# Top-k attention, gated block and routed experts in one kernel: the order of work in the first search slots, and the signals of the last expert

### What does this kernel compute?

```python
scores = scale * np.matmul(q, k.transpose(0, 1, 3, 2))          # q, k, v: 2 x 8 x 576 x 64
kth = np.partition(scores, -32, axis=-1)[..., -32:-31]
scores = np.where(scores >= kth, scores, -1e9)
attn = softmax(scores) @ v                                      # rows: 1152 x 512
xn = x / np.sqrt(np.mean(x * x, -1) + 1e-6) * rms_g
x = (silu(xn @ w_gate) * (xn @ w_val)) @ w_out                  # 512 -> 1536 -> 512
idx = np.argmax(x @ gate2, axis=1)                              # 8 experts, 288 places each
h = np.maximum(disp[e] @ w1[e], 0)                              # disp: the rows by expert, 512 -> 1024
y = h @ w2[e]                                                   # 1024 -> 512
out[i] = prob[i] * y[idx[i], pos[i]]                            # rows past the places stay zero
```

### What was edited?

`EARLY` sets the products of `bridge` in each of the first four search slots: 10, 3, 3, 3 before, 10, 1, 2, 3 now; the group behind the values of the first pair goes from 2 to 1. In the slots 1 to 3 ScalarE does `out_columns` and both `marks` at the end of the slot and no longer at the start of the next; in slots 2 and 3 they now stand ahead of the weight splits (`dense(n, GAMMA)`). GpSimd does its weight pieces of slot 3 ahead of `divide`. At the end TensorE signals `y_half` after the four transposes of the first half of the last expert's rows, and ScalarE's last `rows_back` waits for that signal alone. SyncE loads the count ahead of its waits for the stores, and GpSimd's own waits for them are gone.

```diff
--- before.py
+++ after.py
@@ -38,7 +38,7 @@
 ALPHA, BETA, GAMMA, MARKS = 0, 1, 2, 3
 
 START = (4, 2, 1)
-EARLY = (10, 3)
+EARLY = (10, 1, 2, 3)
 AWAKE = (1, 2)
 
 XA, XB = -4, -3
@@ -221,7 +221,7 @@
             "first_spots chosen out_full out_copied picked ranked_set lneg_set spot_base lexp_set gate_step row_ready seen_set dispatched last_dispatched most_set "
 
             "meta_in xs_in0 xs_in1 w1_a w1_b w2_a w2_b xt_half xt_done xt_act xt_vec h_done h_act h_vec "
-            "yt_done yt_act yt_vec y_done y_act y_vec stored00 stored01 stored10 stored11 "
+            "yt_done yt_act yt_vec y_half y_done y_act y_vec stored00 stored01 stored10 stored11 "
 
             "o_w o_x o_xt o_xtc o_h o_hc o_yt o_ytc o_y o_yc o_st o_free").split()
         s = {n: sem(n) for n in names}
@@ -407,11 +407,12 @@
             with sp.Fori(1, E // 2) as i:
                 refill(i * 2, 0)
                 refill(i * 2 + 1, 1)
+            sp.wait_ge(s["most_set"], 1)
+            over = sp.value_load(most[0:1, 0:1], min_val=0, max_val=N)
+
             for j in range(2):
                 for par in range(2):
                     sp.wait_ge(stored[j][par], 8 * E)
-            sp.wait_ge(s["most_set"], 1)
-            over = sp.value_load(most[0:1, 0:1], min_val=0, max_val=N)
             with sp.If(over > MAIN):
                 with sp.Fori(0, E) as e:
 
@@ -786,7 +787,7 @@
                         pe.wait_ge(s["k_acted"], KC - 1)
                         if g > 1:
                             pe.wait_ge(s["k1_copied"], min(2 * g - 2, KC))
-                        bridge(EARLY[g > 0])
+                        bridge(EARLY[g])
                     early = n - FIRST + 1 if n in (FIRST, FIRST + 1) else None
                     if early:
                         first_block((wg_hi, wg_lo), early, blk[1])
@@ -840,7 +841,7 @@
                     if g < HP - 1:
                         if g > 0:
                             pe.wait_ge(s["k1_copied"], min(2 * g, KC))
-                        bridge(2)
+                        bridge(2 if g > 0 else 1)
                 turn_first_rows(n)
 
             first_rows(2)
@@ -902,6 +903,8 @@
                 for j in range(2):
                     for c in range(CD):
                         last = tr(ps[0:SLOT, 6 + j, c * P:(c + 1) * P], yT[:, c, j * SLOT:(j + 1) * SLOT], ident[:])
+                    if j == 0 and isinstance(e, int) and e == E - 1:
+                        last.then_inc(s["y_half"], 1)
                 last.then_inc(s["y_done"], 1)
 
 
@@ -1162,11 +1165,10 @@
                     if t == 0:
                         value_block(0, 0)
                 elif n <= HP:
-                    if g > 0:
-                        out_columns(g - 1)
-                    if here:
+                    if g == 0:
                         marks(g, 0)
                         marks(g, 1)
+                    if here:
                         probs(g, 0)
                     score_rows(n + 1, 0)
                     if here:
@@ -1189,7 +1191,14 @@
 
                             act.wait_ge(s["k_turned"], KC + i + 1)
                             keys(1, i, blk[i % 2]).then_inc(s["k1_copied"], 1)
-                    dense(n, GAMMA)
+                    if n == 1:
+                        dense(n, GAMMA)
+                    if 0 < n < HP:
+                        out_columns(g)
+                        marks(n, 0)
+                        marks(n, 1)
+                    if n != 1:
+                        dense(n, GAMMA)
                 else:
                     if 0 <= g - 1 < NG:
                         out_columns(g - 1)
@@ -1256,7 +1265,10 @@
                     slots(e + 1, 1 - par)
 
             def rows_back(e, par, later=True):
-                act.wait_ge(s["y_done"], e + 1)
+                if isinstance(e, int) and e == E - 1:
+                    act.wait_ge(s["y_half"], 1)
+                else:
+                    act.wait_ge(s["y_done"], e + 1)
 
                 if isinstance(e, int) and e == 0:
                     act.wait_ge(s["meta_in"], 32)
@@ -1597,9 +1609,9 @@
                     norm_last(t)
                 if t is not None:
                     rms(t)
+                dense(n, ALPHA)
                 if n == HP - 1:
                     divide(0, 0, 0, H - 2)
-                dense(n, ALPHA)
                 dense(n, BETA)
                 dense(n, GAMMA)
                 t = due(n, GAMMA, XA)
@@ -1633,9 +1645,6 @@
                                           ys_all[0][0:REST, 0, :], None, bounds_check=N - 1, oob_is_err=False).then_inc(s["o_st"], 16)
                     pool.wait_ge(s["o_st"], 16 * (e + 1))
                     pool.sem_inc(s["o_free"], 1)
-            for j in range(2):
-                for par in range(2):
-                    pool.wait_ge(stored[j][par], 8 * E)
 
 
 def kernel(**inputs):
```

### Where does the old version spend its time?

One profiled execution on the slowest core, in us unless ns is written; L12 is line 12 of the kernel. 1 busy time (PEld: TensorE's weight loads), 2 busy tenths in 40 slices (PEclk: granted clock), 3 DMA queues, 4 the chain that ended last, 5 costly groups with the idle time before them and its releaser, 6 DMA issues.

```text
span 634.0 us, 11147 instructions
## 1 busy us (share of the span) xinstructions
PE 609.9 (96%) x3935; PEld 469.1 (74%) x3935; DVE 411.4 (65%) x912; ACT 329.5 (52%) x713; POOL 265.9 (42%) x375
## 2 busy tenths in 40 slices
PE   7789899999999999999999999999999999999994
PEld 5466665766766766766766766757589999999994
DVE  4999999999898997998998998902011111011110
ACT  4777877767767766767767757744110111111110
POOL 1877874374365464563654654552310110011101
PEclk9899999999999999999999999999999999999998
DMA  9999800000000000000000000000596686766501
GB/s 240 214 328 383 235 19 0 18 18 2 18 18 1 19 18 2 17 18 2 18 17 2 2 18 1 2 17 1 204 391 217 238 295 207 266 227 227 172 4 37
DMA packets 55182, 65.45 MB, mean 103 GB/s; under 512 B 32282, under 2 KB 32282, under 8 KB 55132
## 3 DMA queue, kind: packets, MB, share of 16 engines
q1 hardware_dynamic: 53388, 60.05, 29.2%
q0 software_dynamic: 1744, 4.76, 2.0%
HBM read 52.89 MB, written 12.30 MB: 103 GB/s over the span
## 4 chain that ended last, share of the span: by engine, by line
PE 85%; DVE 4%; DMA 3%; ACT 2%; POOL 2%; issue 2%; SPq 1%; POOLq 0%; DVEq 0%; ACTq 0%
PE ps L578 13%; PE ps L893 12%; PE ps L876 12%; PE ps L530 7%; PE ps L537 7%; PE ps L531 7%; PE ps L511 6%; PE ps L484 5%; PE ps L495 5%; PE ps L469 4%; DMA q_space<-in_q 2%; PE ps L593 2%; DVE w_top L1406 1%; DVE m L1402 1%; DMA w_loads<-in_moe_w_gate 1%
## 5 line engine op out<-in xcount | busy, mean ns | idle before, releaser
L1595 POOL TENSOR_TENSOR s_ring<-s_ring,z_pair 128x576 f32<-128x576 f32 x72 | 100.9, 1422 | 65.4 <-ACT z_pair L1087 65.4
L1406 DVE MATCH_REPLACE8 w_top<-m,w_top 128x576 f32<-128x576 f32 x144 | 105.8, 743 | 0.0
L1402 DVE MAX8 m<-w_top 128x8 f32<-128x576 f32 x144 | 101.6, 747 | 0.0
L578 PE MATMUL ps<-wo_space,hid 128*128 128x512 f32 x216 | 100.5, 593 | 0.0
L530 PE MATMUL ps<-w_parts,x_hi 128*128 128x512 f32 x196 | 81.7, 417 | 0.0
L531 PE MATMUL ps<-w_parts,x_hi 128*128 128x512 f32 x196 | 77.4, 395 | 0.0
L1620 POOL DMA_INDIRECT out_rows<-arena,s_ring x16 | 15.1, 943 | 145.6 <-DVE arena L1430 143.1
L893 PE MATMUL ps<-arena,w_loads 128*128 128x168 f32 x512 | 75.9, 307 | 0.0
L876 PE MATMUL ps<-arena,w_loads 128*128 128x168 f32 x512 | 74.4, 306 | 0.0
L876 PEld LDWEIGHTS ps<-arena,w_loads 128*128 128x128 f32 x512 | 73.3, 190 | 0.3 <-ACT arena L952 0.2
L893 PEld LDWEIGHTS ps<-arena,w_loads 128*128 128x128 f32 x512 | 73.2, 190 | 0.1
(11 more groups left out here) (143 smaller groups left out, 914.5 us busy)
## 6 DMA issues: line engine op xcount, KB each, us to landing
w_loads<-in_moe_w SPq DMA_DIRECT2D x16, 2048.0 KB, 9.0
dispatched_rows<-drow SPq DMA_DIRECT2D x18, 260.0 KB, 8.1
w_loads<-in_moe_w_gate SPq DMA_DIRECT2D x3, 1024.0 KB, 7.5
w_loads<-in_moe_w_val SPq DMA_DIRECT2D x3, 1024.0 KB, 9.8
wo_space<-in_moe_w_out SPq DMA_DIRECT2D x1, 3072.0 KB, 13.4
arena<-dispatched_rows SPq DMA_DIRECT2D x8, 341.2 KB
out_rows<-drow SPq DMA_DIRECT2D x9, 256.0 KB, 5.8
q_space<-in_q SPq DMA_DIRECT2D x8, 256.0 KB, 3.3
```

Of the source, the lines that this page charges most:

```text
L578: last = mm(out_bank(t), hid[:, c * P:(c + 1) * P], wo_s[:, c, :], start=(c == 0), stop=(c == CF - 1))
L1402: vec.max(m8[:, 2 * (n % 2) + a, i, :], w_top[:, a, :]).then_inc(s["top_step"], 1)
L1406: vec.match_replace(w_top[:, a, :], m8[:, 2 * (n % 2) + a, i, :], w_top[:, a, :], NEG).then_inc(s["top_step"], 1)
L1595: gp.tensor_tensor(row, row, z_pair[:, a, :], ALU.subtract).then_inc(s["lowered"], 1)
```

### How long did it take before?

| | |
|---|---|
| median of 3 runs | 636.25 us (635.13 to 636.54) |
| the profiled execution: its own time | 635.77 us |
| its span | 634.0 us |
| busy: PE / PEld / DVE / ACT / POOL | 609.9 / 469.1 / 411.4 / 329.5 / 265.9 us |
| 15 to 30 us: PE / DVE busy, clock | 10.99 / 15.00 of 15 us, 0.90 |
| 28 to 31 us: PE / DVE busy, clock | 3.00 / 3.00 of 3 us, 0.58 |
| 30 to 45 us: PE / DVE busy, clock | 14.10 / 15.00 of 15 us, 0.98 |
| 45 to 60 us: PE / DVE busy, clock | 13.80 / 15.00 of 15 us, 1.00 |
| 60 to 80 us: PE / DVE busy, clock | 17.72 / 19.22 of 20 us, 1.00 |
| 100 to 440 us: PE / DVE busy, clock | 338.83 / 294.66 of 340 us, 1.00 |
| 620 to 634 us: PE / DVE busy, clock | 5.03 / 1.25 of 14 us, 0.78 |

### Did it help?

The edit hardly moved the run time (-0.44%).

The kernel after takes 633.54 us (median of 6, 632.63 to 633.91), beside it the kernel before 636.37 us (median of 6, 635.13 to 636.60). The ratio is 0.9956, 95% interval 0.9943 to 0.9969: about 2.8 us faster, 2.0 to 3.6.

The account below looks back on a forecast made before the run. VectorE was taken to bound the kernel ahead of the first tile, TensorE from about 100 us on. Terms 0.5 + 0.5 + 0.8 = 1.8 us off 636.25 gave 634.45, say 634.5 us, between 633.4 and 635.8.

Parts of the forecast that it names:

- its three terms: 0.5 us from VectorE's early wait, 0.5 us from ScalarE's earlier signal, 0.8 us from SyncE's earlier load at the end.
- about 0.8 us from SyncE's load of the count: At the end, last store waited for until 631.4, check at 632.3; loading ahead of the wait saves about 0.8 us.
- 0.5 us for VectorE's wait at the first tile's low part: In the search, VectorE's 0.54 us wait for x_hi goes, and about 0.5 us of it reaches TensorE.
- the copies would run about 0.8 us sooner: Behind the search, fewer keep-awake products, earlier clips and a later weight subtraction let copies run about 0.8 us sooner.
- The new order on ScalarE and GpSimd: In the search slots, clips ahead of the weight split and the later weight subtraction help copies run about 0.8 us sooner.
- The signal to ScalarE after four of the last eight transposes: At the end, ScalarE starts scaling its half about 0.5 us sooner, and both stores move with it.
- The feared other side, a clock that stays low and a late search,: In the search, low clock delays scores; VectorE waits about 1 us in three slots: about 638 us; slower: 0.07.

### Why was the prediction right or wrong?

The time lay within the range (633.54 us, forecast 634.5, 633.4 to 635.8), the gain was 2.8 us where 1.8 was forecast, and one of its three terms was given to the wrong cause. That the total came out within the range is in part luck: the prediction had no term for taking away GpSimd's own waits, and these brought what it had put down to SyncE's load.

**The main cause of the measured outcome** is at the end, on GpSimd: its closing DRAIN started only behind its own four waits for the stores. It took 2.12 us there and was over at 633.7, the last of all engines, and the span ended at 634.0. With those waits removed the end of the span comes 4.08 us behind the start of the last store and no longer 5.46, 1.38 us of the 2.8. With nothing else changed the kernel took 0.9982 (0.9971 to 0.9992) of the time before, 1.1 us, and the time from the last transposes to the end of the span fell by 1.30 us. The second cause, of about the same size, is early: products that only keep TensorE awake stood ahead of useful transposes in its order. With fewer of them and the new order on ScalarE and GpSimd, and the end as before, the kernel took 0.9977 (0.9966 to 0.9988), about 1.5 us less; with the fewer products alone 0.9989 (0.9979 to 0.9999), about 0.7 us. The earlier signal to ScalarE, after the first half of the last transposes, added 0.42 us by its trace. Together 1.1 + 1.5 + 0.4 = 3.0 us, inside the 2.0 to 3.6 that was measured; the 1.82 us that the end gained in the trace leave 1.0 us of the 2.8 for the early part.

**The step that failed: about 0.8 us from SyncE's load of the count, moved ahead of its wait for the stores.** It was read from SyncE alone: its wait for the last store was over at 631.4 and its check of the count came at 632.3. But SyncE was not last. It reached its own DRAIN at 632.5 and stood there for more than 1 us, until GpSimd's DRAIN was over at 633.7. With the load moved alone the kernel took 0.9999 (0.9986 to 1.0011) of the time before, an interval that 0.8 us still fits, but its trace leaves no such gain: SyncE was done at 631.1, GpSimd's DRAIN began then, and the end came 5.44 us behind the last store's start as against 5.46. Beside the other two edits of the end the moved load has at most 0.1 us left (9.37 - 1.30 - 0.42 = 7.65 us by the separate runs, 7.55 in the kernel after). The gain of the end came out near the forecast sum (1.82 us measured, 0.5 + 0.8 = 1.3 forecast) with the wrong edit credited.

**The term that was mis-sized: 0.5 us for VectorE's wait at the first tile's low part.** The mechanism held: VectorE was busy without a gap up to there, and the shorter work of the others was hidden, except for this one wait. The forecast that the copies would run about 0.8 us sooner held too: x_hi, the high part from which VectorE makes the low part `x_lo`, starts 0.18 us behind the slot's first maximum (58.62 - 58.44) and no longer 1.08 us (59.21 - 58.13). But the size of the wait was that of a single trace. In five traces with the old numbers of products the wait was between 0.2 and 1.4 us. One more VectorE wait in the profiled execution of before (0.57 us at 80.33, in a chain that began with a load of queries that took 13.63 us to land) did not come back in the other four traces with those products, so it belongs to that execution and not to the change. Executions of before with a lower mean clock took 1.3 us more (636.39 against 635.10 us); with the new numbers alone there was no such difference (634.82 against 634.88 us), with the new order added one of 0.5 us (634.84 against 634.32 us). The change took away the wait in every trace. That it also took away most of what a longer stretch at the lower level costs is the likely reason for a gain above 0.5 us, and a single profile could not show it. It is argued from a split made afterwards and from one trace (the new order alone, clock 0.85 in 12 to 35 us, a wait of 1.36 us), and no run set the clock by itself.

**The new order on ScalarE and GpSimd was given a share of that term, and none was found.** Alone it gave 0.9998 (0.9987 to 1.0009). TensorE turned the probabilities only behind its products, and the clips came hardly sooner: those of the fourth pair started 8.5 us before the first maximum of the slot with `x_lo` (57.90 - 49.45), against 8.3 us in the kernel before (58.13 - 49.80). With fewer products the clips had already come as early as VectorE's maxima allowed, and with the order on top ScalarE waited 1.32 us for GpSimd's bias. The low part of the first tile is a fixed place in VectorE's order. With the fewer products alone `x_lo` already came 2.77 us behind the first maximum, and with the order on top 2.76 us. Whether it adds elsewhere is open: fewer products with the order measured about 1.5 us and without it about 0.7 us, on two chips and with intervals that overlap.

**The signal to ScalarE after four of the last eight transposes** was forecast at 0.5 us and brought 0.42 us by the trace, too little for the times to show (0.9994, 0.9982 to 1.0007).

**The feared other side, a clock that stays low and a late search,** did not come. With fewer products the clock was 0.85 in 12 to 35 us in two of three traces and 0.93 in the third (with the old numbers 0.93 in four and 0.85 in one), and VectorE waited in none of the three. A product at the lower level costs twice: in the kernel after, one keep-awake product (two records) took 1.65 us in 30.1 to 31.8 us, where the granted clock was 0.50, and 0.81 us in 33.5 to 34.3 us, where it was 1.00. The Trainium skill, "TensorE: Matmul & The Clock Gate", section "The HAM clock gate", lists two states, with an effective clock of 1.2 and of 2.4 GHz. The 0.50 and 1.00 of these stretches agree, and 0.93 is then a mix over time.

### What carries over to other kernels?

In this kernel the engine that waited longest in plain sight at the end was not the one that set the end. So compare every engine's closing instructions at the end of a kernel, not only those of the engine that waits for the data: the last one to arrive sets the end, and an engine whose closing work is long should reach it early and leave the waiting to one whose closing work is short. A product that only keeps TensorE awake can reach the path when it stands in program order ahead of work that others wait for, and at the lower clock it holds TensorE twice as long (1.65 against 0.81 us here). Size a wait from several executions, since one profile shows one draw of it.

### What was not expected of the hardware?

GpSimd's closing DRAIN took 2.12 us in all six traces in which it started behind the landing of the stores, 2.1 us after the engine's last store instruction had ended (629.48 in the kernel before). It took 3.72 and 3.73 us in the two (the kernel after, and the one with only GpSimd's waits gone) where it started while that store instruction was still running (627.2 in the kernel after, the instruction from 627.02 to 627.95). In both it was over 3.9 us behind the start of the last store. VectorE's took 0.79 us, and it too ran beside the engine's last instruction: in the kernel before it started at 625.7, the instruction went from 625.72 to 626.47. ScalarE's and SyncE's took 0.01 us. What GpSimd does in its 2.12 us, with none of its instructions under way, no run shows.

The executions of the kernel before differed by 1.3 us with a mean clock that differed by about 0.002. The traces show the lower level between 25 and 33 us and again at the end. In the first of these stretches VectorE, not TensorE, was the limit. How the 1.3 us divides between the two no run shows.
